# Attention and two MLPs on one core: another order inside the steps, transposes a tile later, products with v apart, 48 first tiles

## The chip, the cores and the metric

The kernel runs on one core of one Trainium2 chip. The time is the device time of one execution in microseconds (us), and less is better.

## What is computed

Attention over 4 batches of 8 heads, 576 positions of 64 features, where only scores within `tau` of their row's maximum are kept, then two MLPs (512 to 2048 and back) over the 2304 tokens. All is float32.

```python
scores = scale * np.matmul(q, k.transpose(0, 1, 3, 2))
thresh = np.max(scores, axis=-1, keepdims=True) - tau
scores = np.where(scores >= thresh, scores, -1000000000.0)
attn = np.exp(scores - np.max(scores, axis=-1, keepdims=True))
attn = attn / (np.sum(attn, axis=-1, keepdims=True) + 1e-09)
x = np.matmul(attn, v)                     # heads side by side: 2304 x 512
h = x @ w_in                               # first MLP
g = np.where(h >= 1, h, np.where(h <= -1, 0.0, (h + 1) ** 2 / 4))
x = g @ w_out
h = x @ w2_in                              # second MLP
out = (h - np.tanh(h)) @ w2_out
```

## The kernel before

The work is written out for each engine by hand, in **steps**. All five engines walk the same step numbers s; tables at the top (lines 54 to 115) give each piece of work its step, and each engine's loop takes what is due in s in a written order. Nothing else orders the work but semaphores: an engine runs its own list strictly in order and stops at an instruction whose semaphore is not there.

The attention has 16 pairs of heads (u), and 9 tiles of query rows in each pair, so 144 tiles (n). The ninth tile of a pair holds the last 64 rows of both heads, and its scores take 8 matmuls where others take 4. One tile passes through these pieces:

- PE `scores(n)` (L778) into a PSUM buffer; DVE `row_max(n)` (L636); ACT `exponent(n)` (L493); DVE `threshold(n)` (L642) and `mask(n)` (L650), which also sums the row; DVE `guard_sum` (L657) and `invert_sum` (L663); POOL `normalise(n)` (L409) by that reciprocal.
- PE `turn_prob(n)`: 5 transposes into `ps_pt` (L790), which has one buffer, so they wait for the low half of tile n-1; ACT `pt_high(n)`: the high half in two pieces (L502); DVE `pt_low(n)`: the low half (L668).
- PE `group(u, g)`: four products with v for each pair (L807), 10 matmuls into `ps_o`, which has one buffer; ACT `copy_group` (L513) and DVE `add_group` (L677) empty it, and the next product waits for that sum.
- PE `turn_prep`: 8 pieces of the next pair's q and k are transposed (L753); ACT `stack` (L483, L486) stores them. In the first stage they use `ps_y`, later `ps_o`, shared with the products.

POOL splits each finished pair into x halves (`split_x`, L422 and L425; `X_SPLIT`) and splits the weights of the MLPs (L432, L435).

The MLPs go through 281 **slots**: `hidden(unit)` (L826, 12 matmuls) and `project(unit)` (L846, 12 matmuls). A pass over 288 tokens has 32 units and 34 slots, the first 9 slots have no `project`, two slots in each pass have no `hidden`, and two none of the other kind. Pass b needs the x of four pairs.

So there are three stages. In the **first** the first `NA` = 42 tiles run alone, and `ps_h` is a second buffer for scores. In the **second**, from step `T0` = 43, a tile and a slot share a step: 102 tiles, and 102 slots (`IN_ATT`) spread over steps 43 to 148 by `slot_step`, which leaves five steps up to 149 without a slot. In the **third** slots run alone from step 150 (`PASS3`).

The order within a step is written once for s < NA and once for s >= NA, in the engines' loops at the end of each engine's function. On PE: before NA `turn_prob, turn_prep, group, scores`; after it `scores, hidden, project, turn_prep, turn_prob, group`.

Of the kernel before, what the change touches and what calls it, by code (L numbers as in the profile page):

```python
# [14 lines left out]
def fused_attention_mlps(nc, q, k, v, tau, w1_in, w1_out, w2_in, w2_out, out):  # L15
# [8 lines left out]
    TPP = 9  # L24
# [26 lines left out]
    NOB = S // OB  # L51


    NA = 42
    T0 = NA + 1
    IN_ATT = 3 * SPP
    PASS3 = 150
    NSTEP = PASS3 + NSLOT - IN_ATT + NOB + 2

    def rising(steps):  # L60
        out_ = []
# [4 lines left out]
    SCORES = [n if n < NA else n + 1 for n in range(NTILE)]  # L66
    ROW_MAX = [n + 1 for n in range(NTILE)]
    MASK = [n + 2 if n < NA - 1 else NA if n < NA else n + 1 for n in range(NTILE)]
    TURN_P = [n + 3 for n in range(NTILE)]
    PT_LOW = rising([n + 3 if n < NA - 3 else n + 4 for n in range(NTILE)])  # L70
    GROUP = [TPP * u + (5, 9, 12, 13)[g] for u in range(NPAIR) for g in range(4)]
    QK_HIGH = [TPP * p + (-10, -8, -5, -3)[x] for p in range(NPAIR) for x in range(4)]
    QK_LOW = [TPP * p + (-9, -7, -4, -2)[x] for p in range(NPAIR) for x in range(4)]
    QK_LOAD = [TPP * (p - 1) + (-8, -6, -3, -1)[x] for p in range(NPAIR) for x in range(4)]
# [2 lines left out]
    V_HIGH = [TPP * p + 1 for p in range(NPAIR) for head in range(2)]  # L77
    V_LOW = [TPP * p + (2, 3)[head] for p in range(NPAIR) for head in range(2)]
    V_LOAD = [TPP * p - 4 for p in range(NPAIR)]
    X_SPLIT = [TPP * u + 15 for u in range(NPAIR)]  # L80

    def slot_step(x):
        if x < IN_ATT:
            return T0 + x + x * (PASS3 - T0 - IN_ATT) // IN_ATT
        return PASS3 + x - IN_ATT

    SLOT = [slot_step(x) for x in range(NSLOT)]

    def h_unit(x):
        b, at = divmod(x, SPP)  # L90
# [40 lines left out]
    with ExitStack() as ctx:  # L131
# [99 lines left out]
        def due(table, s):  # L231
            return [n for n in range(len(table)) if table[n] == s]
# [223 lines left out]
        def _(act):  # L456
# [113 lines left out]
                stack(0, y)  # L570
            for s in range(-10, NSTEP):
                units = [x for x in range(NSLOT) if SLOT[x] == s]
                for n in due(GROUP, s - 1):
                    copy_group(*divmod(n, 4))
                if s < NA:
                    for n in due(TURN_P, s):
                        pt_high(n, 0)
                        pt_high(n, 1)
                for n in due(ROW_MAX, s):
                    exponent(n)  # L580
                for x in units:
                    if h_unit(x) is not None:
                        first_curve(h_unit(x))
                if s < NA:
                    for n in due(TURN_QK, s):
                        if n >= 8:
                            stack(*divmod(n, 8))
                for x in units:
                    if h_unit(x) is not None:
                        second_curve(h_unit(x))  # L590
                for n in due(QK_HIGH, s):
                    if n >= 4:
                        qk_high(*divmod(n, 4))
                for n in due(V_HIGH, s):
                    v_high(*divmod(n, 2))
                for x in units:
                    if h_unit(x) is not None:
                        g_high(h_unit(x))
                for x in units:
                    if p_unit(x) is not None:  # L600
                        copy_y(p_unit(x))
                if s >= NA:
                    for n in due(TURN_QK, s):
                        if n >= 8:
                            stack(*divmod(n, 8))
                    for n in due(TURN_P, s):
                        pt_high(n, 0)
                        pt_high(n, 1)
                for n in due(OUT, s):
                    copy_out(B + n // NOB, n % NOB)  # L610

        @block.vector
        def _(dve):
# [89 lines left out]

            for s in range(0, NSTEP):
                units = [x for x in range(NSLOT) if SLOT[x] == s]
                for n in due(ROW_MAX, s):
                    row_max(n)
                if s >= NA:
                    for n in due(ROW_MAX, s):
                        threshold(n)  # L710
                    for n in due(PT_LOW, s):
                        pt_low(n)
                    for n in due(GROUP, s - 1):
                        add_group(*divmod(n, 4))
                for n in due(MASK, s):
                    mask(n)
                if s < NA:
                    for n in due(ROW_MAX, s):
                        threshold(n)
                for n in due(MASK, s):  # L720
                    guard_sum(n)
                if s < NA:
                    for n in due(PT_LOW, s):
                        pt_low(n)
                for n in due(MASK, s):
                    invert_sum(n)
                for x in units:
                    if h_unit(x) is not None:
                        g_full(h_unit(x))
                if s < NA:  # L730
                    for n in due(GROUP, s - 1):
                        add_group(*divmod(n, 4))
                for x in units:
                    if p_unit(x) is not None:
                        add_y(p_unit(x))
                for x in units:
                    if h_unit(x) is not None:
                        g_low(h_unit(x))

        @block.tensor  # L740
        def _(pe):
            def turn_prep(p, y):
                head, which, piece = y // 4, y // 2 % 2, y % 2
                bank = prep_bank(p, y)
                pe.wait_ge(qk_lo_done, 4 * p + y // 2 + 1)
                if p > 0:
                    pe.wait_ge(prep_stacked, 8 * p + y)
                    if TURN_QK[8 * p + y] >= NA:
                        pe.wait_ge(x_added, len([g for g in GROUP if g < TURN_QK[8 * p + y]]))
                elif y >= 4:  # L750
                    pe.wait_ge(prep_stacked, y - 3)
                for t in range(3):
                    last = nc.tensor.transpose(bank[:, t * NB:(t + 1) * NB],  # L753
                                               qk_halves[:, which, 3 * piece + t, :],
                                               ident[0:NB, 0:NB])
                last.then_inc(prep_turned, 1)
# [37 lines left out]
            def group(u, g):  # L794
# [2 lines left out]
                pe.wait_ge(v_lo_done, 2 * u + 1 + head)  # L797
                if 4 * u + g > 0:
                    pe.wait_ge(x_added, 4 * u + g)
                here = len([y for y in TURN_QK if NA <= y <= GROUP[4 * u + g]])  # L800
                if here:
                    before = len([y for y in TURN_QK if y < NA])
                    pe.wait_ge(prep_stacked, before + here)
# [66 lines left out]
            for s in range(-7, NSTEP):  # L870
                units = [x for x in range(NSLOT) if SLOT[x] == s]
                if s < NA:
                    for n in due(TURN_P, s):
                        turn_prob(n)
                    for n in due(TURN_QK, s):
                        if n >= 8:
                            turn_prep(*divmod(n, 8))
                    for n in due(GROUP, s):
                        group(*divmod(n, 4))
                for n in due(SCORES, s):  # L880
                    scores(n)
                if s >= NA:
                    for x in units:
                        if h_unit(x) is not None:
# [6 lines left out]
                            turn_prep(*divmod(n, 8))  # L891
                    for n in due(TURN_P, s):
                        turn_prob(n)
                    for n in due(GROUP, s):
                        group(*divmod(n, 4))
                    for n in due(OUT, s):
                        turn_out(B + n // NOB, n % NOB)

# [24 lines left out]
```

## Time and profile before

| | us |
|---|---|
| median of 3 runs | 1305.99 (1304.64 to 1306.85) |
| the profiled execution's own time | 1301.45 |
| its span, first to last instruction | 1299.7 |
| PE busy | 1174.0 (90%) |
| POOL / DVE / ACT busy | 747.7 / 719.6 / 629.5 |

The span is what the instructions cover; the execution's own time is 1.75 us more, and the median of the runs is 4.5 us above that. A busy PE is an upper bound, since matmuls are pipelined and their ends are modelled: 24 matmuls of 288 columns that stand 3.2 us apart show durations of 0.29 us each. PE is then read by the starts of its rows and by what it waited for.

### The profile page before, as it was taken

What the parts mean: (1) busy time and instruction counts of PE and PEld (TensorE: products, weight loads), DVE (VectorE), ACT (ScalarE), POOL (GpSimd) and SP (SyncE); (2) the same over time, 40 slices, a digit from 0 to 9 for tenths busy, and PEclk for the clock granted to TensorE, in tenths of its full rate; (3) what the DMA queues carried; (4) which work ended last, traced back from release to release, by engine and by line L of the source; (5) the groups of instructions that cost most, each with busy time, mean ns of one, the idle gap of its engine ahead of it and who ended that gap; (6) DMA issues with size and microseconds to landing.
All of it is one profiled execution on the core that took longest, in us unless ns stands there. A gap on an engine that the chain in (4) does not pass through costs nothing.

```text
span 1299.7 us, 24523 instructions
## 1 busy us (share of the span) xinstructions
PE 1174.0 (90%) x8624; PEld 1144.6 (88%) x8624; DVE 719.6 (55%) x1804; ACT 629.5 (48%) x1481; POOL 747.7 (58%) x850
## 2 busy tenths in 40 slices
PE   5777767998979999979989989999999999999997
PEld 4666656998978999869989989999999999999997
DVE  5676656776857767757668733443343333344242
ACT  5555546765746766646666535433223323322421
POOL 2334444756645666546566656766756666675562
PEclk9778789999989999989999999999999999999999
DMA  4111212322313323223322223324323333432422
GB/s 96 41 39 46 51 46 53 85 78 68 86 48 106 93 69 89 70 56 91 96 60 67 66 76 118 102 89 126 100 83 117 115 94 92 118 101 82 118 82 62
DMA packets 204936, 106.45 MB, mean 82 GB/s; under 512 B 63248, under 2 KB 194320, under 8 KB 204816
## 3 DMA queue, kind: packets, MB, share of 16 engines
q1 hardware_dynamic: 204816, 104.89, 28.8%
q8 instruction: 71, 1.16, 0.4%
q14 instruction: 49, 0.40, 0.1%
HBM read 85.98 MB, written 9.44 MB: 73 GB/s over the span
## 4 chain that ended last, share of the span: by engine, by line
PE 69%; DVE 16%; issue 7%; ACT 5%; POOL 2%; DMA 1%; SPq 0%; ACTq 0%; POOLq 0%; DVEq 0%
PE ps_h L826 26%; PE ps_y L846 15%; PE ps_o L846 10%; PE ps_o L807 8%; PE ps_scores L778 5%; DVE prob L650 4%; DVE neg_max L636 3%; PE ps_pt L790 3%; DVE ps_h L686 2%; POOL prob L409 1%; DVE x_raw L677 1%; ACT g_halves L538 1%; DVE pt_second L668 1%; DVE g_halves L693 1%; DVE thresh L642 1%
## 5 line engine op out<-in xcount | busy, mean ns | idle before, releaser
L826 PE MATMUL ps_h<-x_halves,w_hi 128*128 128x288 f32 x2048 | 422.3, 298 | 21.4 <-POOL x_halves L425 19.7
L826 PEld LDWEIGHTS ps_h<-x_halves,w_hi 128*128 128x128 f32 x2048 | 331.5, 190 | 23.4 <-POOL x_halves L425 20.6
L435 POOL TENSOR_TENSOR w_lo<-w_raw,w_hi 128x512 fp32r<-128x512 f32 x256 | 330.0, 1289 | 21.3
L826 PE MATMUL ps_h<-x_halves,w_lo 128*128 128x288 f32 x1024 | 304.2, 297 | 0.0
L409 POOL TENSOR_SCALAR prob<-prob,row_inv 128x576 f32<-128x576 f32 x144 | 107.8, 749 | 318.0 <-DVE row_inv L663 317.9
L846 PE MATMUL ps_y<-g_halves,w_hi 128*128 128x288 f32 x1408 | 285.9, 295 | 0.1
L432 POOL TENSOR_SCALAR w_hi<-w_raw 128x512 fp32r<-128x512 f32 x256 | 159.0, 621 | 167.4 <-PE ps_o L846 132.1
L846 PEld LDWEIGHTS ps_y<-g_halves,w_hi 128*128 128x128 f32 x1408 | 225.8, 188 | 0.3 <-issue 0.3
L846 PE MATMUL ps_y<-g_halves,w_lo 128*128 128x288 f32 x704 | 207.5, 295 | 0.0
L826 PEld LDWEIGHTS ps_h<-x_halves,w_lo 128*128 128x128 f32 x1024 | 194.7, 190 | 0.0
L538 ACT ACTIVATE g_halves<-ps_h 128x288 fp32r<-128x288 f32 x256 | 105.5, 412 | 156.6 <-DVE ps_h L686 77.7
L636 DVE TENSOR_REDUCE neg_max<-ps_scores 128x1 f32<-128x576 f32 x123 | 92.9, 755 | 130.6 <-PE ps_scores L778 130.2
L689 DVE TENSOR_TENSOR ps_h<-ps_h,curve 128x288 f32<-128x288 f32 x128 | 59.7, 467 | 173.1 <-ACT curve L526 173.1
L526 ACT ACTIVATE curve<-ps_h 128x288 f32<-128x288 f32 x128 | 52.7, 412 | 204.4 <-PE ps_h L826 204.4
L693 DVE TENSOR_TENSOR g_halves<-ps_h,g_halves 128x288 fp32r<-128x288 f32 x256 | 116.2, 454 | 50.0 <-ACT g_halves L538 44.6
L790 PE MATMUL ps_pt<-ident,prob 128*128 128x128 f32 x720 | 111.7, 289 | 32.0 <-POOL prob L409 22.5
L846 PEld LDWEIGHTS ps_y<-g_halves,w_lo 128*128 128x128 f32 x704 | 132.7, 188 | 0.0
L846 PE MATMUL ps_o<-g_halves,w_hi 128*128 128x288 f32 x640 | 129.9, 295 | 0.0
L493 ACT ACTIVATE prob<-ps_scores,neg_max 128x576 f32<-128x576 f32 x123 | 91.5, 744 | 72.5 <-DVE neg_max L636 71.7
L790 PEld LDWEIGHTS ps_pt<-ident,prob 128*128 128x128 f32 x720 | 85.9, 148 | 40.7 <-POOL prob L409 29.6
L778 PE MATMUL ps_scores<-k_stack,q_stack 128*128 128x288 f32 x548 | 104.9, 320 | 5.3 <-DVE prob L650 3.6
L846 PEld LDWEIGHTS ps_o<-g_halves,w_hi 128*128 128x128 f32 x640 | 102.6, 188 | 0.0
(70 smaller groups left out, 1713.1 us busy)
## 6 DMA issues: line engine op xcount, KB each, us to landing
w_raw<-in_moe_w_in_dram SPq DMA_DIRECT2D x128, 256.0 KB, 2.8
w_raw<-in_moe_w_out_dram SPq DMA_DIRECT2D x128, 256.0 KB, 2.8
k_stack<-k_stack SPq DMA_DIRECT2D x64, 144.0 KB, 2.9
qk_raw<-in_q_dram SPq DMA_DIRECT2D x32, 144.0 KB, 2.9
qk_raw<-in_k_dram SPq DMA_DIRECT2D x32, 144.0 KB, 2.7
x_rows<-y_first SPq DMA_DIRECT2D x16, 288.0 KB, 3.3
x_raw<-x_rows SPq DMA_DIRECT2D x16, 288.0 KB, 3.2
out_dram<-out_rows_sb SPq DMA_DIRECT2D x24, 192.0 KB, 2.1
```

The lines of the kernel that those rows point to most:

```text
L409: nc.gpsimd.tensor_scalar(x, x, row_inv[:, n % 4:n % 4 + 1], 1.0, ALU.mult, ALU.mult).then_inc(norm_done, 1)
L432: nc.gpsimd.tensor_scalar(hi, raw, 1.0, 1.0, ALU.mult, ALU.mult).then_inc(w_hi_done, 1)
L435: nc.gpsimd.tensor_tensor(lo, raw, hi, ALU.subtract).then_inc(w_ready, 1)
L493: nc.scalar.activation(o, scores_view(n), ACT.Exp, bias=neg_max[:, n % 4:n % 4 + 1], scale=1.0).then_inc(exp_done, 1)
L538: nc.scalar.activation(g_slot(unit, 0), ps_h[:, unit % 2, 0:TOK], ACT.Copy).then_inc(g_hi_done, 1)
L636: nc.vector.tensor_reduce(neg_max[:, n % 4:n % 4 + 1], scores_view(n), AX.XY, ALU.max, negate=True).then_inc(max_done, 1)
L693: nc.vector.tensor_tensor(g_slot(unit, 1), ps_h[:, unit % 2, 0:TOK], g_slot(unit, 0), ALU.subtract).then_inc(g_ready, 1)
L778: last = nc.tensor.matmul(scores_view(n)[:, x], w, k_stack[:, par, head, half, x * HALF:(x + 1) * HALF], start=m == 0, stop=m == len(todo) ...
L790: last = nc.tensor.transpose(ps_pt[:, pt_column(kt):pt_column(kt) + P], prob[:, n % 3, kt * P:(kt + 1) * P], ident[:])
L807: last = nc.tensor.matmul(ps_o[:, 0:GROUP_N[g]], v_stack[:, u % 2, head, kt, :], src, start=kt == 0 and half == 0, stop=kt == KT - 1 and h ...
L826: last = nc.tensor.matmul(ps_h[:, unit % 2, 0:TOK], w_half(w, n)[:, kt * P:(kt + 1) * P], x_halves[:, b % 2, x, kt, t * TOK:(t + 1) * TOK] ...
L846: last = nc.tensor.matmul(y_bank(unit)[:, 0:TOK], w_half(w, n)[:, c * P:(c + 1) * P], g_halves[:, quarter % 2, c, t, g, :], start=c == 0 a ...
```

## The change

- `TURN_P`: in the first stage the transposes of a tile come a step later (n+4, not n+3), and the low halves stay beside them; `NA` goes from 42 to 48.
- DVE: `invert_sum` goes ahead of `pt_low` in the first stage.
- `GROUP`: the products of a pair move from steps 5, 9, 12, 13 to 7, 10, 13, 15 in the first stage and to 6, 10, 13, 14 in the second. On PE they go behind `scores`: last in the step in the first stage, and ahead of `hidden` in the second.
- `ADD_GROUP`: ACT's copy and DVE's sum of a product stay one step behind it in the first stage; in the second they come into its own step, the copy behind the exponent, the sum behind the reciprocal and ahead of `g_full`.
- `X_SPLIT` follows the last product of the pair by one step.
- `SLOT`: one slot in each step from `T0` = 49, with no step left out.

```diff
-    NA = 42
+    NA = 48
     T0 = NA + 1
-    IN_ATT = 3 * SPP
-    PASS3 = 150
-    NSTEP = PASS3 + NSLOT - IN_ATT + NOB + 2
+    NSTEP = T0 + NSLOT + NOB + 2
...
-    TURN_P = [n + 3 for n in range(NTILE)]
-    PT_LOW = rising([n + 3 if n < NA - 3 else n + 4 for n in range(NTILE)])
-    GROUP = [TPP * u + (5, 9, 12, 13)[g] for u in range(NPAIR) for g in range(4)]
+    TURN_P = rising([n + 4 if n < NA - 4 else n + 3 for n in range(NTILE)])
+    PT_LOW = [n + 4 for n in range(NTILE)]
+    GROUP = [TPP * u + (early if TPP * u + early < NA else late) for u in range(NPAIR)
+             for early, late in ((7, 6), (10, 10), (13, 13), (15, 14))]
+    ADD_GROUP = [at + 1 if at < NA else at for at in GROUP]
...
-    X_SPLIT = [TPP * u + 15 for u in range(NPAIR)]
-
-    def slot_step(x):
-        if x < IN_ATT:
-            return T0 + x + x * (PASS3 - T0 - IN_ATT) // IN_ATT
-        return PASS3 + x - IN_ATT
-
-    SLOT = [slot_step(x) for x in range(NSLOT)]
+    X_SPLIT = [GROUP[4 * u + 3] + 1 for u in range(NPAIR)]
+
+    SLOT = [T0 + x for x in range(NSLOT)]
...
@@ ACT @@
-                for n in due(GROUP, s - 1):
-                    copy_group(*divmod(n, 4))
                 if s < NA:
+                    for n in due(ADD_GROUP, s):
+                        copy_group(*divmod(n, 4))
                     for n in due(TURN_P, s):
                         pt_high(n, 0)
                         pt_high(n, 1)
                 for n in due(ROW_MAX, s):
                     exponent(n)
+                if s >= NA:
+                    for n in due(ADD_GROUP, s):
+                        copy_group(*divmod(n, 4))
...
@@ DVE @@
                     for n in due(PT_LOW, s):
                         pt_low(n)
-                    for n in due(GROUP, s - 1):
-                        add_group(*divmod(n, 4))
                 for n in due(MASK, s):
                     mask(n)
...
                 for n in due(MASK, s):
                     guard_sum(n)
+                for n in due(MASK, s):
+                    invert_sum(n)
                 if s < NA:
                     for n in due(PT_LOW, s):
                         pt_low(n)
-                for n in due(MASK, s):
-                    invert_sum(n)
+                for n in due(ADD_GROUP, s):
+                    add_group(*divmod(n, 4))
                 for x in units:
                     if h_unit(x) is not None:
                         g_full(h_unit(x))
-                if s < NA:
-                    for n in due(GROUP, s - 1):
-                        add_group(*divmod(n, 4))
...
@@ PE, waits @@
-                        pe.wait_ge(x_added, len([g for g in GROUP if g < TURN_QK[8 * p + y]]))
+                        pe.wait_ge(x_added, len([g for g in GROUP if g <= TURN_QK[8 * p + y]]))
...
-                here = len([y for y in TURN_QK if NA <= y <= GROUP[4 * u + g]])
+                here = len([y for y in TURN_QK if NA <= y < GROUP[4 * u + g]])
...
@@ PE, loop @@
                     for n in due(TURN_QK, s):
                         if n >= 8:
                             turn_prep(*divmod(n, 8))
-                    for n in due(GROUP, s):
-                        group(*divmod(n, 4))
                 for n in due(SCORES, s):
                     scores(n)
+                for n in due(GROUP, s):
+                    group(*divmod(n, 4))
...
                     for n in due(TURN_P, s):
                         turn_prob(n)
-                    for n in due(GROUP, s):
-                        group(*divmod(n, 4))
```

PE in the first stage, around two products of one pair. Before (5 transposes L790, prep L753, product L807, scores L778):

```order
L790 MATMUL ps_pt<-ident,prob 128x128 x5
L753 MATMUL ps_y<-ident,qk_halves 128x96 x3
L807 MATMUL ps_o<-pt_second,v_stack 128x320 x10
L778 MATMUL ps_h<-k_stack,q_stack 128x288 x4
L790 MATMUL ps_pt<-ident,prob 128x128 x5
L753 MATMUL ps_y<-ident,qk_halves 128x96 x3
L807 MATMUL ps_o<-pt_first,v_stack 128x256 x10
L778 MATMUL ps_scores<-k_stack,q_stack 128x288 x4
```

The same engine and stage now (L785, L748, L802 and L773 are the same four):

```order
L785 MATMUL ps_pt<-ident,prob 128x128 x5
L748 MATMUL ps_y<-ident,qk_halves 128x96 x3
L773 MATMUL ps_h<-k_stack,q_stack 128x288 x4
L802 MATMUL ps_o<-pt_second,v_stack 128x320 x10
L785 MATMUL ps_pt<-ident,prob 128x128 x5
L748 MATMUL ps_y<-ident,qk_halves 128x96 x3
L773 MATMUL ps_scores<-k_stack,q_stack 128x288 x4
L785 MATMUL ps_pt<-ident,prob 128x128 x5
L748 MATMUL ps_y<-ident,qk_halves 128x96 x3
L773 MATMUL ps_h<-k_stack,q_stack 128x288 x4
L802 MATMUL ps_o<-pt_second,v_stack 128x320 x10
```

A product now stands behind its step's scores, and the two 320-column products have a step without one between them.

DVE in the first stage, one step and the start of the next, before:

```order
L636 TENSOR_REDUCE neg_max<-ps_scores 128x1
L650 SCALAR_TENSOR_TENSOR prob,row_sum<-ps_h,thresh,prob 128x576
L642 TENSOR_SCALAR thresh<-neg_max,tau_eff 128x1
L657 TENSOR_SCALAR row_sum<-row_sum 128x1
L668 TENSOR_TENSOR pt_first<-ps_pt,pt_first 128x5x128
L663 RECIPROCAL row_inv<-row_sum 128x1
L677 TENSOR_TENSOR x_raw<-ps_o,o_half 64x320
```

And now:

```order
L634 TENSOR_REDUCE neg_max<-ps_h 128x1
L648 SCALAR_TENSOR_TENSOR prob,row_sum<-ps_scores,thresh,prob 128x576
L640 TENSOR_SCALAR thresh<-neg_max,tau_eff 128x1
L655 TENSOR_SCALAR row_sum<-row_sum 128x1
L661 RECIPROCAL row_inv<-row_sum 128x1
L666 TENSOR_TENSOR pt_first<-ps_pt,pt_first 128x5x128
L675 TENSOR_TENSOR x_raw<-ps_o,o_half 64x320
```

The reciprocal, on which POOL's `normalise` waits, no longer stands behind the low half, which waits for this step's transposes.

PE in the second stage, from the end of one step into the next, before:

```order
L846 MATMUL ps_y<-g_halves,w_lo 128x288
L753 MATMUL ps_o<-ident,qk_halves 128x96 x3
L790 MATMUL ps_pt<-ident,prob 128x128 x5
L807 MATMUL ps_o<-pt_second,v_stack 128x320 x10
L778 MATMUL ps_scores<-k_stack,q_stack 128x288 x4
L826 MATMUL ps_h<-x_halves,w_hi 128x288 x2
```

And now:

```order
L841 MATMUL ps_y<-g_halves,w_lo 128x288
L748 MATMUL ps_o<-ident,qk_halves 128x96 x3
L785 MATMUL ps_pt<-ident,prob 128x128 x5
L773 MATMUL ps_scores<-k_stack,q_stack 128x288 x4
L802 MATMUL ps_o<-pt_second,v_stack 128x320 x10
L821 MATMUL ps_h<-x_halves,w_hi 128x288 x2
```

Between the prep transposes, which fill `ps_o`, and the product, which needs `ps_o` emptied, the scores of the next step now stand as well.

## Rows read from the trace of the kernel before

**Rows 1.** Windows by stage: length, busy time by engine, PEclk, DMA share, GB/s.
```profile
14.51:181.19 166.68, 115.13 (x665) 103.04 (x664) 114.02 (x319) 90.42 (x216) 68.53 (x91) 0.84 0.20 49
181.19:739.00 557.81, 504.61 (x3809) 490.55 (x3810) 398.29 (x1012) 348.42 (x822) 330.20 (x391) 0.98 0.27 74
```

**Rows 2.** Timeline, PE: first matmuls of the first and of the second pass.
```profile
181.19 0.85 PE L826 MATMUL ps_h<-x_halves,w_hi 128*128 128x288 f32 x2 [3.81 <-POOL x_halves L425]
...
377.01 0.85 PE L826 MATMUL ps_h<-x_halves,w_hi 128*128 128x288 f32 x2 [6.24 <-POOL x_halves L425]
```

**Rows 3.** Waits of PE from 12 to 184 us: total, times, longest.
```profile
PE ps_pt L790 <- POOL prob L409: 22.5, 22, 1.6
PE ps_o L807 <- DVE x_raw L677: 18.5, 8, 2.5
```

**Rows 4.** Timeline, DVE, first stage: row maximum of tiles 14 and 23 (start, length, wait).
```profile
64.40 0.76 DVE L636 TENSOR_REDUCE neg_max<-ps_scores 128x1 f32<-128x576 f32 x1 [3.37 <-PE ps_scores L778]
...
101.03 0.76 DVE L636 TENSOR_REDUCE neg_max<-ps_h 128x1 f32<-128x576 f32 x1 [2.97 <-PE ps_h L778]
```

**Rows 5.** Timeline, all engines, one first-stage step without a product.
```profile
151.85 0.43 DVE L677 TENSOR_TENSOR x_raw<-ps_o,o_half 64x256 f32<-64x256 f32 x1
151.91 0.75 POOL L409 TENSOR_SCALAR prob<-prob,row_inv 128x576 f32<-128x576 f32 x1 [1.46 <-DVE row_inv L663]
152.31 0.76 DVE L636 TENSOR_REDUCE neg_max<-ps_h 128x1 f32<-128x576 f32 x1
...
152.72 0.77 PE L790 MATMUL ps_pt<-ident,prob 128*128 128x128 f32 x5 [1.27 <-POOL prob L409]
153.10 0.82 DVE L650 SCALAR_TENSOR_TENSOR prob<-ps_scores,thresh,prob 128x576 f32<-128x576 f32 x1
...
153.98 1.33 PE L778 MATMUL ps_scores<-k_stack,q_stack 128*128 128x288 f32 x4 [0.25 <-DVE prob L650]
154.10 0.82 DVE L668 TENSOR_TENSOR pt_second<-ps_pt,pt_second 128x640 fp32r<-128x640 f32 x1
...
154.84 0.15 DVE L663 RECIPROCAL row_inv<-row_sum 128x1 f32<-128x1 f32 x1
```

**Rows 6.** Timeline, PE, first stage: two products of one pair.
```profile
84.79 1.33 PE L790 MATMUL ps_pt<-ident,prob 128*128 128x128 f32 x5 [0.66 <-POOL prob L409]
...
86.31 2.83 PE L807 MATMUL ps_o<-pt_second,v_stack 128*128 128x320 f32 x10
...
92.71 1.70 PE L807 MATMUL ps_o<-pt_second,v_stack 128*128 128x320 f32 x10 [2.25 <-DVE x_raw L677]
94.24 0.70 PE L778 MATMUL ps_scores<-k_stack,q_stack 128*128 128x288 f32 x4
```

**Rows 7.** Timeline, PE, second stage: a product, scores, a whole slot, transposes, scores.
```profile
342.46 1.43 PE L807 MATMUL ps_o<-pt_first,v_stack 128*128 128x256 f32 x10 [0.15 <-ACT k_stack L486]
343.73 0.70 PE L778 MATMUL ps_scores<-k_stack,q_stack 128*128 128x288 f32 x4
344.26 0.43 PE L826 MATMUL ps_h<-x_halves,w_hi 128*128 128x288 f32 x2
...
347.45 0.71 PE L790 MATMUL ps_pt<-ident,prob 128*128 128x128 f32 x5
347.92 0.78 PE L778 MATMUL ps_scores<-k_stack,q_stack 128*128 128x288 f32 x4
```

**Rows 8.** Waits of PE from 184 to 740 us.
```profile
PE ps_o L807 <- ACT k_stack L486: 17.2, 25, 1.5
PE ps_h L826 <- POOL x_halves L425: 12.5, 2, 6.2
PE ps_o L753 <- DVE x_raw L677: 8.0, 8, 2.3
...
PE ps_o L807 <- ACT q_stack L483: 4.6, 10, 1.6
```

**Rows 9.** Waits of PE from 740 us to the end.
```profile
PE ps_h L826 <- POOL x_halves L425: 3.4, 1, 3.4
```

## The prediction

> **What bounds the kernel now.** I read the windows by stage first. From 14.5 us, where the first row maximum begins, to 181.19, where the first MLP matmul does, no engine is full: PE is busy 115 of 167 us, DVE 114, ACT 90, POOL 69, and the granted clock is 0.84 [rows 1]. That stage is a chain of hand-overs. In the second stage PE is busy 505 of 558 us at a clock of 0.98 [rows 1], so it is bound by PE, and each wait of PE there is time lost. The third stage is PE alone, and the change touches only its start.
>
> Then the waits. In the first stage PE waited 22.5 us for POOL's normalised tile before the transposes, and 18.5 us, in 8 waits of up to 2.5, for the sum that empties `ps_o` before a product [rows 3]. A pair takes 36.63 us there, from the row maximum of tile 14 to that of tile 23 (64.40 to 101.03), both after waits of 3 us for scores that stand behind such a product [rows 4].
>
> **First stage, steps without a product.** Before, the step is a ring: normalise at 151.91, transposes at 152.72, low half at 154.10, reciprocal at 154.84, and the next normalise waits for that reciprocal [rows 5]. That is 2.93 us and a hop back to POOL, 3.2 a step. The change cuts the ring twice: the reciprocal no longer stands behind the low half, and a tile has a whole step more before its transposes. What is late next is DVE's own list: maximum to mask 0.79, mask to low half 1.00, low half to reciprocal 0.74, and 0.15 for the reciprocal [rows 5], so **2.7 us**. POOL's normalise now runs beside the low half and has over two us to spare. Two other rings fit: scores start 0.88 after the mask (153.98 against 153.10), and last 0.85 with a warm clock or the 1.33 of that row at the low one, which with the maximum's 0.79 makes 2.5 or 3.0; transposes to low half 1.38 and 0.82 for the low half make 2.2.
>
> One coupling is new. With three `prob` buffers, the exponent of tile s-1 now needs the transposes of tile s-4 in its own step, where before they were a step old. They start with the step, the high halves take 0.8 after them, the exponent 0.7, and the mask that needs it is a step away. I cost it at nothing; DVE's list covers it.
>
> **Steps with a product.** A product takes 1.53 us of 320 columns (92.71 to 94.24) at the high clock [rows 6], and 1.27 of 256 columns (342.46 to 343.73) [rows 7]. Before, scores stood behind it, so DVE had nothing to do until it was over. Now it stands behind scores and delays the next step's transposes alone. With T the start of a maximum, scores start at T+1.67 and are issued by 2.2, the product ends at 3.5 to 3.75, which is 0.8 to 1.05 into the next step, and the low half, 1.38 behind the transposes, comes 0.3 to 0.55 later than DVE would take it. The first product of a pair stands one step behind the last of the pair before, waits for its sum at the end of DVE's list, and costs 0.8. Each adds a sum of 0.45 (151.85 to 152.31) [rows 5]. So 3.4, 3.7, 3.7 and 3.9 for the four, 2.7 for the other five, and 0.4 for the ninth tile's double scores: 28.6 a pair, **3.2 a step at the high clock**.
>
> At the low clock five transposes take 1.33 instead of 0.77 [rows 5, 6], and transposes with prep and the 320-column product follow at about twice the distance (84.79 to 86.31, and a product of 2.83) [rows 6]. The same sum with those gives 3.0 for a plain step and 5.0 to 5.5 for one with a product: 36.9 a pair, 4.1 a step. The clock of 0.84 [rows 1] says that a third of the stage was at 1.2 GHz; I take the same share, 31.2 a pair, **3.47 a step**. All warm and all cold are the bounds, 3.2 and 4.1.
>
> Six steps without a product bring tile 6 to 14.5 + 6 x 2.7 = 31; 40 steps of 3.47 bring tile 46 to 169.5. Then the change-over: step 47 does two tiles' transposes (one low half between them, 2.3 us later), step 48 two masks; with the lists above the first MLP matmul starts 8 us after tile 46's maximum, at **177.5**. Before, it was at 181.19, with a wait of 3.8 for the x halves [rows 2], which the new plan does not have: they are due at step 43, the pass at 49. The first stage gives 3.7 us and six tiles more. By the bounds the start is at 166 or 202.
>
> The rule that speaks against this is in the Trainium skill, "TensorE: Matmul & The Clock Gate", section "Why this matters for your kernels": leave no idle gaps between bursts of matmuls, or the clock falls back to half. By that rule, products taken apart would leave the stage at the low clock, which is the first rival below; no row of the new order can show it yet, and rows 6 show only that one product ran at the low clock and the next, 6.4 us later and behind a wait of 2.25, at the high one.
>
> **Six tiles fewer in the second stage.** A tile costs PE 0.47 us of transposes (347.45 to 347.92), 0.53 of scores (343.73 to 344.26) [rows 7], 0.25 for its share of prep (three transposes at that rate) and 4/9 of 1.4 for products: 1.9. With a tile's double scores, six tiles are **-11.6**. The slots that move to the third stage cost there what they cost here, 3.19 (344.26 to 347.45) [rows 7].
>
> **Waits in the second stage.**
> - x halves: 12.5 us in two waits [rows 8]. The second pass was due at step 78, the same step as its last x split. Now the split is due at 78 and the pass at 83, for the third pass at 114 and 117. **-12.5**. After the wait at 377.01 the first two matmuls took 0.85 instead of 0.43 [rows 2, 7], and a slot of 12 matmuls with its prep and transposes behind it runs at half speed: 2.1 us for each wait, **-4.2**.
> - Products behind prep: 17.2 and 4.6 us, 35 waits of 0.6 [rows 8], because ACT has not yet emptied `ps_o` of the prep transposes just ahead. Now the next step's scores stand between, 0.53 us [rows 7], with ACT's store starting at once in most steps. I leave 5 us for steps without `project` and those with an extra copy: **-16.8**.
> - Prep behind a sum: 8.0 in 8 waits [rows 8], in steps where a slot or half of one is missing. Five empty steps are gone; but the sum now comes in the product's own step, and prep of that step waits for it. By DVE's list it is done 4.1 us after the step's scores start, and prep comes 5.2 after (0.53, a product, 3.2 of slot). I leave 3 for the slots without `project`: **-5**.
> - Transposes that wait for the low half ahead of them belong to steps with `hidden` alone, of which there are as many: 0.
>
> **Third stage.** The third wait for x halves, 3.4 [rows 9]: the split is due one step ahead of the pass, not in its step: **-2**.
>
> Sum: 3.7 + 11.6 + 12.5 + 4.2 + 16.8 + 5 + 2 = 55.8 us. The profiled execution took 1301.45 us, so 1245.7; the median of the runs shown lies 4.5 us above it, so the forecast is **1250**. Its own range is 1236 to 1266: 12 less for an all-warm first stage (and a little less of the rest), and 16 more for half of the way to a cold one, 12, and 4 of waits that stay.
>
> **Rivals.**
> - *The first stage stays at the low clock, or a ring I took for slack binds at the same price.* 4.1 a step, start at 202 instead of 177.5: **1275**. For it: the granted clock is already 0.84 there, with products that stand closer. Against it: the steps get shorter, so PE's work per us rises. Chance 0.12.
> - *The second-stage waits only change their names.* If the 16.8 and 5 stay, as waits of products for ACT's copies, or of prep: **1272**. For it: ACT and DVE lists are as long as before. Against: 0.53 us of scores now covers the 0.6 us mean of those waits. Chance 0.10. With the first rival as well, 1297, chance 0.04.
> - *Slower: the sum in the product's own step.* Three products of each pair have prep in their step, 32 in the stage. If ACT's copy, behind the exponent, or DVE's sum, behind mask and reciprocal, came too late, PE would stop at prep with the whole next step behind it. The longest such wait now is 2.3 us [rows 8]; 32 of those are 74 us: **1323**. It turns the sign when the sum comes more than 1.8 us after PE has finished the slot, that is 7 us after scores, where I count 4.1. Chance 0.04.
> - *The change does not do what it says*: excluded by the order of instructions, which shows all of it.
>
> **Chances.** The forecast has 0.70. From the three cases of gain and the forecast come 0.95 for faster by over 0.2% (2.6 us, about what a measurement of this kernel can tell from no change), 0.01 for within it, and 0.04 for slower. The range reaches over both single rivals and the lower end of the forecast's own: 1234 to 1276.
>
> **What would show it.** Right: a pair in the first stage at 29 to 33 us, tile-to-tile 2.7 where no product is near; PE's waits for POOL before transposes near zero; the first MLP matmul at 170 to 185, with no wait for x halves there or at the second and third pass; a pair in the second stage some 3 us shorter than now. Wrong: a granted clock of 0.7 in the first stage; waits of prep for `x_raw` in dozens; transposes late by more than the product's 1 us in the first stage, which would show as DVE waiting for ACT's high halves.

## The result and the profile after

The changed kernel takes **1220.07 us** (median of 4 runs, 1216.09 to 1222.13) against 1306.42 for the kernel before on the same chip: a ratio of 0.9335 (0.9307 to 0.9364), 86 us less where the forecast had 56. The time lies below the range. Its profiled execution took 1218.97 us, with a span of 1217.2.

Windows by stage, changed kernel (columns as in [rows 1]):

```profile
14.44:169.30 154.86, 115.34 (x759) 102.85 (x759) 131.06 (x360) 102.38 (x246) 77.72 (x103) 0.93 0.24 57
169.30:654.00 484.70, 472.83 (x3673) 466.38 (x3673) 382.67 (x967) 334.28 (x787) 317.36 (x374) 1.00 0.30 83
654.00:1217.20 563.20, 552.76 (x4168) 550.00 (x4166) 205.66 (x467) 185.76 (x435) 350.26 (x367) 0.99 0.33 99
```

The first stage is 12 us shorter than in [rows 1], though it does 48 tiles instead of 42. PE's instructions there rose in number and its busy time hardly (665 to 759 matmuls in the trace, 115.13 to 115.34 us), with a granted clock that rose from 0.84 to 0.93. In the second stage PE is now idle for 12 of 485 us, against 53 of 558.

PE's waits in the first stage, changed kernel (total, times, longest), against [rows 3]:

```profile
PE ps_h L773 <- DVE prob L648: 9.2, 14, 1.0
PE ps_scores L773 <- DVE prob L648: 8.2, 11, 1.1
PE ps_o L802 <- DVE x_raw L675: 6.0, 4, 1.5
PE ps_pt L785 <- DVE pt_second L666: 5.4, 6, 1.7
PE ps_pt L785 <- DVE pt_first L666: 5.3, 9, 0.9
PE ps_pt L785 <- POOL prob L404: 3.7, 10, 0.4
```

Waits for POOL fell from 22.5 to 3.7 and waits for the sum from 18.5 to 6.0. What PE waits for now is DVE's list: mask and low half. On DVE the change reads the same way. Its waits in the first stage, before:

```profile
DVE neg_max L636 <- PE ps_scores L778: 24.7, 15, 4.8
DVE neg_max L636 <- PE ps_h L778: 20.7, 12, 3.5
DVE pt_first L668 <- ACT pt_first L502: 8.4, 13, 1.1
DVE pt_second L668 <- ACT pt_second L502: 1.7, 4, 0.7
```

And now:

```profile
DVE pt_first L666 <- ACT pt_first L497: 9.7, 9, 1.8
DVE neg_max L634 <- PE ps_scores L773: 7.0, 5, 4.8
DVE pt_second L666 <- ACT pt_second L497: 5.8, 9, 1.4
DVE neg_max L634 <- PE ps_h L773: 3.4, 5, 1.3
```

DVE waited 45.4 us for scores, and now 10.4. Its waits for the high halves grew from 10.1 us to 15.5, in 18 places, each just ahead of a product's sum. A plain step and one behind a product, timeline of DVE with ACT's copy of that product (start, length, wait):

```profile
82.23 0.74 DVE L634 TENSOR_REDUCE neg_max<-ps_h 128x1 f32<-128x576 f32 x1
82.90 0.80 DVE L648 SCALAR_TENSOR_TENSOR prob<-ps_scores,thresh,prob 128x576 f32<-128x576 f32 x1
...
83.93 0.16 DVE L661 RECIPROCAL row_inv<-row_sum 128x1 f32<-128x1 f32 x1
84.01 0.80 DVE L666 TENSOR_TENSOR pt_second<-ps_pt,pt_second 128x640 fp32r<-128x640 f32 x1
84.73 0.75 DVE L634 TENSOR_REDUCE neg_max<-ps_scores 128x1 f32<-128x576 f32 x1
...
86.05 0.43 ACT L508 ACTIVATE o_half<-ps_o 64x320 f32<-64x320 f32 x1 [1.25 <-PE ps_o L802]
...
87.30 0.82 DVE L666 TENSOR_TENSOR pt_second<-ps_pt,pt_second 128x640 fp32r<-128x640 f32 x1 [0.71 <-ACT pt_second L497]
88.16 0.57 DVE L675 TENSOR_TENSOR x_raw<-ps_o,o_half 64x256 f32<-64x256 f32 x2
88.76 0.76 DVE L634 TENSOR_REDUCE neg_max<-ps_h 128x1 f32<-128x576 f32 x1
```

The plain step takes 2.50 us (82.23 to 84.73), the other 4.03. PE's waits in the second stage, against [rows 8]; no wait for x halves is left:

```profile
PE ps_pt L785 <- DVE pt_second L666: 4.7, 6, 2.0
PE ps_o L802 <- ACT k_stack L481: 3.2, 4, 1.1
PE ps_o L802 <- ACT q_stack L478: 2.1, 3, 0.9
PE ps_pt L785 <- DVE pt_first L666: 1.0, 2, 0.7
PE ps_o L748 <- DVE x_raw L675: 0.5, 2, 0.3
```

The same stage by the waits of the weight loads (PEld), first before:

```profile
PEld ps_o L807 <- issue: 30.8, 41, 1.8
PEld ps_h L826 <- POOL x_halves L425: 12.9, 2, 6.5
PEld ps_pt L790 <- issue: 10.9, 10, 2.2
PEld ps_o L753 <- issue: 9.6, 8, 2.5
```

And now:

```profile
PEld ps_pt L785 <- issue: 7.6, 11, 2.1
PEld ps_o L802 <- issue: 7.3, 10, 1.3
PEld ps_o L748 <- issue: 0.9, 2, 0.5
```

The products' waits are 30.8 us in the weight loads and 21.8 in the matmul rows from which I costed them [rows 8]. Each matmul waits behind its weight load, so I take both rows to tell of the same stops. By the weight loads, products and prep lost 40.4 us before and lose 8.2 now: 32.2, where the sum had 16.8 + 5 = 21.8. The matmul rows have 29.8 before and 5.8 now: 24.0.

### The profile page after: what moved, and what is told of

It is laid out like the page before. It is cut to its first block, busy times and chain, and to the rows that moved or that the text cites. A ratio compares the mean times of both kernels' runs of the same rounds, so it can differ in the third digit from the quotient of the medians.

```text
span 1217.2 us, 24522 instructions
## 1 busy us (share of the span) xinstructions
PE 1146.6 (94%) x8624; PEld 1124.4 (92%) x8624; DVE 722.9 (59%) x1804; ACT 629.5 (52%) x1481; POOL 747.0 (61%) x850
## 4 chain that ended last, share of the span: by engine, by line
PE 84%; DVE 8%; issue 4%; ACT 3%; DMA 1%; SPq 0%; POOL 0%; ACTq 0%; DVEq 0%
PE ps_h L821 32%; PE ps_y L841 23%; PE ps_o L841 10%; PE ps_o L802 8%; PE ps_scores L773 5%; PE ps_pt L785 4%; DVE prob L648 2%; DVE neg_max L634 2%; PE ps_o L748 1%; PE ps_h L773 1%; PE ps_pt L856 1%; DVE x_raw L675 1%; DVE g_halves L691 0%; DVE ps_h L684 0%; DVE pt_first L666 0%
## 5 line engine op out<-in xcount | busy, mean ns | idle before, releaser
L821 PE MATMUL ps_h<-x_halves,w_hi 128*128 128x288 f32 x2048 | 417.0, 296 | 2.7 <-DVE g_halves L691 2.7
L821 PEld LDWEIGHTS ps_h<-x_halves,w_hi 128*128 128x128 f32 x2048 | 327.9, 188 | 3.7 <-issue 2.5
L821 PEld LDWEIGHTS ps_h<-x_halves,w_lo 128*128 128x128 f32 x1024 | 192.2, 188 | 0.0
L687 DVE TENSOR_TENSOR ps_h<-ps_h,curve 128x288 f32<-128x288 f32 x128 | 59.7, 466 | 173.2 <-ACT curve L521 173.2
L785 PE MATMUL ps_pt<-ident,prob 128*128 128x128 f32 x720 | 105.0, 277 | 20.6 <-DVE pt_second L666 10.1
L684 DVE SCALAR_TENSOR_TENSOR ps_h<-curve,ps_h 128x288 f32<-128x288 f32 x128 | 58.3, 455 | 92.0 <-ACT curve L527 92.0
L773 PE MATMUL ps_scores<-k_stack,q_stack 128*128 128x288 f32 x536 | 103.4, 320 | 10.0 <-DVE prob L648 8.2
L518 ACT ACTIVATE curve<-ps_h,half_col 128x288 f32<-128x288 f32 x128 | 64.1, 501 | 88.8 <-PE ps_h L821 86.9
```

The lines of the kernel that those rows point to most:

```text
L773: last = nc.tensor.matmul(scores_view(n)[:, x], w, k_stack[:, par, head, half, x * HALF:(x + 1) * HALF], start=m == 0, stop=m == len(todo) ...
L785: last = nc.tensor.transpose(ps_pt[:, pt_column(kt):pt_column(kt) + P], prob[:, n % 3, kt * P:(kt + 1) * P], ident[:])
L821: last = nc.tensor.matmul(ps_h[:, unit % 2, 0:TOK], w_half(w, n)[:, kt * P:(kt + 1) * P], x_halves[:, b % 2, x, kt, t * TOK:(t + 1) * TOK] ...
```

## The experiments

The theory after the result: the gain is three things that nearly add up, the first-stage order, the second-stage order, and the plan (48 tiles, a slot in every step). The rivals were that one of them does all, or that parts of the first-stage order are idle. In the tables "first" is the start of the first MLP matmul and "rest" what the span holds behind it; times are medians, ratios are to the kernel before, measured beside each run. It took 1302.5 to 1307.8 us there, so differences of a few us between two medians can be chance. Edits are to the changed kernel unless another is named.

**Order without plan, plan without order.** The first run has the new orders with 42 tiles and the old slots (`slot_step` as before):

```diff
-    NA = 48
+    NA = 42
...
-    SLOT = [T0 + x for x in range(NSLOT)]
+    SLOT = [slot_step(x) for x in range(NSLOT)]
```

> The new orders with the old plan of 42 first tiles and slots spread with empty steps. Theory (order and plan add up): the first stage ends some 20 us earlier with six tiles less, those cost 12 us of PE later, and the three waits for x halves come back with the low clock behind them (12.5 + 3.4 + 3.8 us and 6 us of clock): about 1238. Rival (the 48 first tiles carry little): 1222 or less. Rival (they carry most): over 1260.

The second is the kernel before with `NA = 48` and a slot in each step, all orders old.

> The old orders with 48 first tiles and a slot in each step. Theory: six tiles at the old 4.07 us each cost 24 us and save 12, the waits for x halves go with the low clock behind them (some 22 us): about 1297. If the plan carried most of the gain: under 1265.

| kernel | us | ratio | first | rest |
|---|---|---|---|---|
| before | 1306.42 | 1 | 181.2 | 1118.5 |
| order only | 1238.11 | 0.9493 (0.9471 to 0.9516) | 153.4 | 1084.7 |
| tiles only | 1284.37 | 0.9850 (0.9829 to 0.9872) | 201.6 | 1080.6 |
| changed | 1220.07 | 0.9335 (0.9307 to 0.9364) | 169.3 | 1047.9 |

Order only came out as expected; tiles only was 13 us better. The four make a square that nearly adds up. In the rest, the order is worth 33.8 us at 42 tiles and 32.7 at 48, the plan 37.9 with the old orders and 36.8 with the new. In the first stage the order is worth 27.8 and 32.3, and six more tiles cost 20.4 and 15.9. PE's waits in the rest of order only (total, times, longest):

```profile
PE ps_h L828 <- POOL x_halves L427: 12.8, 3, 4.7
PE ps_o L755 <- DVE x_raw L682: 4.4, 7, 2.0
PE ps_o L809 <- ACT k_stack L488: 2.3, 3, 0.9
```

The same view of tiles only:

```profile
PE ps_o L800 <- ACT k_stack L479: 22.4, 29, 1.5
PE ps_o L800 <- ACT q_stack L476: 5.7, 9, 1.6
```

The plan takes away the waits for x halves, the order those of products for ACT. No run takes the plan's two parts, 48 tiles and the steps without a slot, apart.

**The second-stage order put back.** Products at 5, 9, 12 and 13, last in the step behind the transposes, copy and sum a step later, for s >= NA alone (the semaphore counts and `X_SPLIT` follow; the loops of ACT and DVE are left out here). Place, steps and sum go back together; no run takes them apart.

```diff
-             for early, late in ((7, 6), (10, 10), (13, 13), (15, 14))]
-    ADD_GROUP = [at + 1 if at < NA else at for at in GROUP]
+             for early, late in ((7, 5), (10, 9), (13, 12), (15, 13))]
+    ADD_GROUP = [at + 1 for at in GROUP]
...
-                for n in due(GROUP, s):
-                    group(*divmod(n, 4))
+                if s < NA:
+                    for n in due(GROUP, s):
+                        group(*divmod(n, 4))
...
+                    for n in due(GROUP, s):
+                        group(*divmod(n, 4))
```

> The second stage alone gets its old order back: products at the end of the step behind the transposes, at steps 5, 9, 12 and 13, their sums a step later. If a wait costs what PE's idle rows show, the 24 us of waits that went (products behind prep, prep behind sums) come back: 1243. If it costs what the idle rows of the weight loads show (31 and 10 us, against 8 now), 33 us come back: 1253. The first pass starts at 169 us in both.

1251.28 us, ratio 0.9607 (0.9580 to 0.9633): 31 us more than the changed kernel by the medians, 36 by the ratios, and the rest grew by 35.6 in the profiles. That fits the account by the weight loads (1253) and not the one by the matmul rows (1243). The products' waits there, by PE's matmul rows:

```profile
PE ps_o L801 <- ACT k_stack L481: 22.3, 29, 1.5
PE ps_o L801 <- ACT q_stack L478: 5.7, 9, 1.6
```

And by the weight loads:

```profile
PEld ps_o L801 <- issue: 35.9, 38, 1.8
```

The matmul rows show 28.0 us for 38 stops, the weight loads 35.9 for as many. The changed kernel has some of these waits too (5.3 and 7.3), so what the time has to be held against is the growth: all waits of PE in the rest grew by 24.8 us in the matmul rows (17.4 to 42.2) and by 31.5 in the weight loads (24.7 to 56.2). Neither reaches all of the 35.6; the last 4 us are open. Where the difference lies can be read in [rows 7]: five transposes last 0.71 us there, but the next instruction, which did not wait, starts 0.47 after them. A stop behind such a row looks 0.24 too short, which for 38 stops would be 9 us.

**More tiles first.** `NA = 54`.

> 54 first tiles, six more. Theory: each takes 3.27 us in the first stage and saves 1.95 us of PE in the second, where no wait for x halves is left to remove: 8 us more, 1228. Rival (more first tiles are a gain in themselves): under 1217.

1226.49 us, 0.9385 (0.9360 to 0.9409): the first stage 17.5 longer, the rest 11.6 shorter (20.7 and 12.6 against the repeat below). Six tiles cost PE in the second stage about what the prediction worked out, 11.6; beyond that, no wait was left to remove. So the plan pays through the waits that it removes, not through its tiles.

**First stage: the products.** One run puts them back ahead of scores, another back to the old distances (5, 9, 12 and 13, each two steps later), a third does both:

```diff
@@ ahead of scores, for s < NA @@
+                    for n in due(GROUP, s):
+                        group(*divmod(n, 4))
                 for n in due(SCORES, s):
                     scores(n)
@@ old distances @@
-             for early, late in ((7, 6), (10, 10), (13, 13), (15, 14))]
+             for early, late in ((7, 6), (11, 10), (14, 13), (15, 14))]
```

> In the first stage the products stay at their new steps 7, 10, 13, 15 but stand ahead of the step's scores again. Theory (being apart is what counts): scores come 0.5 to 0.7 us later in those steps where now the low half comes 0.3 to 0.8 later, so 0 to 5 us more: 1220 to 1225. Rival (the place behind the scores is what counts): 1.3 us for each of 21 products, 1245.

> In the first stage the products stand at 7, 11, 14, 15, in three neighbouring steps with the next pair's first, as before the change in spacing, but behind the scores and with both cuts. Theory (neighbours wait for each other's sums, one more such wait of 0.8 to 1.5 us a pair): 5 to 8 us more, 1225 to 1228. Rival (being apart carried the gain): 7 us a pair, 1255.

> First stage alone: products ahead of the scores again and at 7, 11, 14, 15, in three neighbouring steps; both cuts of the ring kept. Theory (a product that stands ahead of the scores and waits for its neighbour's sum holds up the scores, and DVE with them; place and spacing cost little alone, 5 and 4 us, and much together): 2 us for each of ten such products, 1235 to 1245. Rival (the two costs add): 1226 to 1230.

| products | 7, 10, 13, 15 | 7, 11, 14, 15 |
|---|---|---|
| behind scores | 1220.07 | 1222.82 (0.9366, 0.9343 to 0.9389) |
| ahead of scores | 1224.06 (0.9367, 0.9341 to 0.9392) | 1242.48 (0.9511, 0.9484 to 0.9539) |

Alone each looks worth 3 to 4 us, with intervals that overlap the changed kernel's; together they are worth 22. The granted clock of the stage is 0.93 and 0.92 in the runs with one part undone, and 0.86 with both, so part of the 22 is the clock; how much, no run shows. The mechanism stands in the timeline of PE with both undone:

```profile
63.63 2.47 PE L802 MATMUL ps_o<-pt_first,v_stack 128*128 128x256 f32 x10 [2.59 <-DVE x_raw L675]
65.90 1.08 PE L773 MATMUL ps_scores<-k_stack,q_stack 128*128 128x288 f32 x4
...
91.70 1.70 PE L802 MATMUL ps_o<-pt_second,v_stack 128*128 128x320 f32 x10 [2.38 <-DVE x_raw L675]
93.23 0.70 PE L773 MATMUL ps_scores<-k_stack,q_stack 128*128 128x288 f32 x4
```

Waits of PE and DVE in the first stage of the same kernel:

```profile
PE ps_o L802 <- DVE x_raw L675: 19.5, 8, 2.6
...
DVE neg_max L634 <- PE ps_h L773: 27.7, 11, 5.1
DVE neg_max L634 <- PE ps_scores L773: 23.8, 14, 4.7
```

A product one step behind the last one waits up to 2.6 us for the sum. Ahead of scores, that wait holds the scores too, and DVE, which has nothing else to do, waits 51.5 us for them. With only the distances undone the waits are there (11.3 us in 8 stops), but scores are already out; with only the place undone there are 4 such waits instead of 8 (10.4 us).

**First stage: the ring.** Before, two things were in POOL's ring: the transposes in the step of the normalise, and the reciprocal behind the low half. One run puts transposes, low halves and products a step earlier, one puts the reciprocal back, one both, and one both with the products ahead of scores:

```diff
@@ transposes early @@
-    TURN_P = rising([n + 4 if n < NA - 4 else n + 3 for n in range(NTILE)])
-    PT_LOW = [n + 4 for n in range(NTILE)]
+    TURN_P = [n + 3 for n in range(NTILE)]
+    PT_LOW = rising([n + 3 if n < NA - 3 else n + 4 for n in range(NTILE)])
...
-             for early, late in ((7, 6), (10, 10), (13, 13), (15, 14))]
+             for early, late in ((6, 6), (9, 10), (12, 13), (14, 14))]
@@ reciprocal behind pt_low, for s < NA @@
                     for n in due(PT_LOW, s):
                         pt_low(n)
+                    for n in due(MASK, s):
+                        invert_sum(n)
```

> In the first stage the transposes, low halves and products come one tile earlier again, with the reciprocal still ahead of the low half. Theory (either of the two cuts opens the ring): normalise ends 0.1 to 0.2 us after the next step begins, so 0.2 us in the plain steps: 1224. Rival (the later transposes carry it): 0.7 us in the five plain steps of each pair, 1238.

> In the first stage the reciprocal goes back behind the low half, with the transposes a tile later as now. Theory: normalise starts 0.8 us later and has over two to spare: 1220. Rival (the reciprocal carries it): 1238.

> In the first stage both cuts of the ring undone: transposes, low halves and products a tile earlier, and the reciprocal behind the low half; products apart and behind the scores, and the second stage, as in the changed kernel. Theory (either cut opens the ring, so each alone is worth nothing and both are worth much): plain steps go from 2.5 back to 3.2 us, 0.7 for each of some 45 steps, 20 to 30 us more: 1240 to 1250, and PE's waits for POOL before transposes return. Rival (the ring never bound, the places of the products did it all): 1220 to 1225.

> First stage alone: both cuts of the ring undone and products ahead of the scores, at their new distances. Theory (a product between transposes and scores lies beside the ring, which goes on through ACT and DVE, so it costs what it cost alone or less): 1230 to 1236. Rival (ring and place cost more together): over 1240.

| kernel | us | ratio | first |
|---|---|---|---|
| changed | 1220.07 | 0.9335 (0.9307 to 0.9364) | 169.3 |
| transposes early | 1215.12 | 0.9295 (0.9271 to 0.9318) | 166.2 |
| reciprocal behind | 1225.17 | 0.9372 (0.9348 to 0.9396) | 173.2 |
| both | 1229.87 | 0.9419 (0.9398 to 0.9439) | 180.2 |
| both, product ahead | 1240.32 | 0.9494 (0.9466 to 0.9521) | 191.3 |

Either cut alone opens the ring: early transposes cost nothing (if anything they gain a few us), the old reciprocal costs 5. Only with both undone does PE wait for POOL again, and the time is 10 us longer:

```profile
PE ps_pt L788 <- POOL prob L404: 33.7, 30, 1.8
```

That is more waiting than in [rows 3], yet it costs 10 us where I had expected 20 to 30; that the waits now fall beside DVE's list is argued, not shown. With the products ahead of scores as well, it is 6 us more than the two parts alone add up to: the rival's case (over 1240), not the theory's.

**The same kernel again.**

> The changed kernel once more, as the measure for the other runs of this round: 0.9335 of the kernel before.

1218.74 us, 0.9340 (0.9317 to 0.9364). Its first MLP matmul came at 166.1 with a clock of 0.96 in the stage, where the first profile has 169.3 and 0.93. Single profiles thus place "first" to about 3 us, and differences below that are read from the medians alone; those of the single cuts, 5 us each way, are near the limit of those too.

**A better order.** DVE still takes the low half ahead of the sum, and in the timeline above it waits there until 87.30 for ACT's high halves, while ACT's copy, which the sum needs, has ended at 86.48. The next run swaps the two loops, and the last also brings the transposes, low halves and products a step forward as above:

```diff
+                for n in due(ADD_GROUP, s):
+                    add_group(*divmod(n, 4))
                 if s < NA:
                     for n in due(PT_LOW, s):
                         pt_low(n)
-                for n in due(ADD_GROUP, s):
-                    add_group(*divmod(n, 4))
```

> In the first stage DVE's sum of a product goes ahead of the low half, into the 0.4 to 0.8 us in which DVE waits there for ACT's high halves. Theory: four sums a pair, 0.4 us each, are hidden, and the first product of the next pair starts earlier: 8 us less, 1212. Rival (ACT's copy comes too late and the sum now holds up the low half): 1220 to 1226.

> The sum ahead of the low half, and the transposes and products a tile earlier, together in the first stage. Theory: with the sum in DVE's gap, DVE is already full (93% in the first stage of that run), so the earlier transposes add nothing: 1202 to 1206. Rival (their gains add): 1200 or less.

Sum first takes 1204.20 us, 0.9242 (0.9224 to 0.9260), twice the gain expected; with early transposes it is **1199.17**, 0.9186 (0.9166 to 0.9206), the fastest kernel of this study. I had expected nothing from the second edit; the rival, that the gains add, came true with 5 us. Windows of the first stage, sum first:

```profile
14.40:152.60 138.20, 109.56 (x758) 96.44 (x758) 129.00 (x359) 102.51 (x246) 77.55 (x103) 0.98 0.26 64
```

And with both edits:

```profile
14.40:149.20 134.80, 107.86 (x759) 93.77 (x757) 127.88 (x358) 101.14 (x246) 75.49 (x100) 1.00 0.26 64
```

DVE is busy 127.88 of 134.80 us: DVE now bounds the stage. Its wait for the high halves fell from 15.5 us to 1.6 with the sum first, since the low half now comes later than they do, and PE's wait for the sum is gone.

## Why the prediction was wrong

The direction and the main mechanisms were right; two terms of the sum were sized wrongly, the first stage's share of the low clock (too large) and the second stage's waits of products and prep (too small). Of the profiled execution, 26.7 us lie between forecast (1245.7) and measurement (1218.97): 8.2 in the first stage, 18.5 behind it. The other 3 us are the median, which lies 1.1 above the profiled execution and not 4.5.

- **First stage, the clock share.** The step "I take the same share, 31.2 a pair" failed. The pairs took 28.47, 29.43 and 30.81, and from tile 6 (28.98) to tile 46 (157.87) the steps average 3.22, not 3.47: 9.6 us. The granted clock of the stage was 0.93 rather than 0.84. That 3.22 meets my all-warm bound of 3.2 is luck in part. The shortest that each of a pair's nine steps took, in this profile and in that of the repeat, add up to 27.8. If those are the warm steps, my warm sum of 28.6 was 0.8 too long, and of the 1.6 us that a pair came in under the forecast on average, half is the warm sum and half the clock. What the clock costs shows between two executions of the changed kernel: the third pair took 30.81 at a granted clock of 0.89, and 28.50 at 0.94 in the repeat. I had kept the old share and had not counted the waits that go: POOL and sums held PE for 43.7 us at 0.79 (tiles only), for 9.7 here, and for 2.6 at 1.00 in the fastest order. In between, the clock does not follow these waits strictly: both cuts undone had 37.8 us at 0.90, and with the products ahead as well 33.4 at 0.84. The Trainium skill, "TensorE: Matmul & The Clock Gate", section "Why this matters for your kernels", asks for no idle gaps between bursts of matmuls, or the clock falls back to half. The traces agree at the two ends. In my prediction I had turned that rule against the change, by counting products taken apart as gaps. How far shorter steps raised the clock, and how far the clock shortened the steps, no run separates.
- **The plain step.** 2.50 us, not 2.7: the reciprocal adds 0.08 and not 0.15, and maximum to mask is 0.67, not 0.79; both stood in the trace before as well (0.67 from 67.24 to 67.91, 0.07 from 66.85 to 66.92), and the one step of [rows 5] was too narrow a sample. Tile 6 came at 28.98 instead of 31, 2 us, though only two of the six steps before it took the 2.5; the first took 0.95, since tile 1's scores were there already, and the next three 2.7 to 2.9.
- **The change-over.** 11.4 us from tile 46's maximum to the first MLP matmul, not 8: 3.4 the other way.
- **Products behind prep, prep behind a sum.** "-16.8" and "-5" measured 33 together (square above). The mechanism was right, the size was read from rows that show too little: the weight loads' waits gave 32.2. That is 11 of the 18.5. Some 2 of the 11 were caution: I left 8 us for stops that stay, and 5.8 stayed in the matmul rows.
- **x halves and low clock behind.** All waits for x halves are gone, as predicted. Six tiles were worth 11.6, as predicted (54 tiles). The plan as a whole was forecast at 30.3 in the rest (11.6, 12.5, 4.2 and 2) and measured 36.8 to 37.9. The remaining 7 us were not taken apart. Order only lost 3.9 us more than the changed kernel in waits of prep for sums, which is part of it. Another part is likely the low clock behind the waits, which I had at 4.2: from order only to the changed kernel PE's busy time in the rest fell by 21.6 us (1047.16 to 1025.60), 10.0 more than the tiles' 11.6, with the clock up from 0.98 to 1.00.
- **The products' delay of the transposes.** It was forecast at 0.3 to 0.55 us for most products; DVE's waits for the high halves average 0.86 in 18 places and reach 1.85. They are 15.5 us, but 10.1 were there before. They were DVE's largest wait that was left, and taking the sum first gave 16 us, with a clock that rose from 0.93 to 0.98.

**The rivals.** The low clock didn't stay. The waits didn't change names: products still wait 5.3 us for ACT and prep 0.5 for sums. The slower case had prep waiting 2.3 us in 32 places; it waits 0.5 us in two. **The signs named in advance**: a pair at 29 to 33 (28.5 to 30.8), first MLP matmul at 170 to 185 (169.3), POOL's waits near zero (3.7), a second-stage pair some 3 us shorter (50.28 to 46.43, from tile 53's maximum to tile 62's before and 61's to 70's now) all came inside what was named or just past its better end. One sign of being wrong came as well: DVE waits for ACT's high halves, by more than the product's 1 us in four of the 18 places (1.41 to 1.85).

## What to carry to other kernels

An instruction that may have to wait belongs behind the work that others need from the same engine; whether that pays depends on what it waits for, so place and distance are changed together and each alone can look worthless (3 to 4 us each, 22 together). A ring needs one cut: of two edits that open the same ring, the second is worth little (here 10 us for both, 5 or nothing for one). And price PE's stops by the weight loads' idle time as well as by the matmuls' before choosing, and do not carry a stage's clock over when its waits will go.

## What the runs showed of the hardware

- In the traces, waits in PE's matmul rows fall short of the time they cost: 28.0 us for 38 stops where the weight loads show 35.9. Undoing the order raised PE's waits by 24.8 us in the matmul rows, by 31.5 in the weight loads, and the time by 31 to 36. The likely reason is that the modelled end of a matmul row reaches into the stop (0.71 us for transposes whose successor starts after 0.47; in the same way the 24 matmuls of a slot take 3.19 us together and show 0.29 each).
- DVE's durations overlap: the rows of the plain step last 0.74, 0.80, 0.16 and 0.80 and follow one another by 0.67, 1.03 (two small ones between), 0.08 and 0.72. Rows added by length would give more than the 2.50 us of the step.
- The granted clock of a stage that PE does not fill moved with the order of instructions alone: 0.79, 0.84, 0.86, 0.90, 0.93, 0.98 and 1.00 in first stages of the same 48 tiles, and 0.93 and 0.96 in two executions of one kernel.
